# A chunked recurrence: its opening in another order, and its corrections as four column tiles

**Trace summary.** The page is one execution under the profiler, slowest core; times in us unless marked ns, Lnnn a source line. Parts: engine busy times, 40 slices in busy tenths (PEclk is TensorE's granted clock), DMA queues, the critical chain, the costliest instruction groups (busy, mean ns, idle before and its releaser), DMA issues. The chain is left out here.

```text
span 1447.9 us, 28759 instructions
## 1 busy us (share of the span) xinstructions
PE 1291.4 (89%) x11000; PEld 1129.6 (78%) x11000; DVE 733.2 (51%) x2029; ACT 456.3 (32%) x1247; POOL 342.0 (24%) x549
## 2 busy tenths in 40 slices
PE   1079999999999999999945889999999999999999
PEld 0058878888888888888744778889889898889898
DVE  6965665665665644444328644554245534455211
ACT  3123333333332322222123434343334324333211
POOL 5245725726726615400016000000000000000000
PEclk9999999999999999999858899999999999999999
DMA  7354244245244242120044010000100001000000
GB/s 185 65 113 97 56 122 105 59 111 113 60 113 101 57 96 56 53 56 20 11 140 120 1 33 0 11 1 10 42 1 10 11 3 40 10 1 10 10 10 19
DMA packets 115733, 77.13 MB, mean 53 GB/s; under 512 B 80921, under 2 KB 105617, under 8 KB 115601
## 3 DMA queue, kind: packets, MB, share of 16 engines
q1 hardware_dynamic: 115601, 75.30, 21.1%
HBM read 61.12 MB, written 14.16 MB: 52 GB/s over the span
## 5 line engine op out<-in xcount | busy, mean ns | idle before, releaser
L913 PE MATMUL bank<-us,wc 128*128 128x256 f32 x1152 | 156.6, 290 | 4.3 <-DVE qks L1306 4.3
L913 PEld LDWEIGHTS bank<-us,wc 128*128 128x128 f32 x1152 | 146.7, 194 | 5.8 <-DVE qks L1306 4.7
L913 PE MATMUL ybank<-wc,h 128*128 128x320 f32 x864 | 145.4, 315 | 0.0
L913 PEld LDWEIGHTS ybank<-wc,h 128*128 128x128 f32 x864 | 130.7, 191 | 0.2
L1349 DVE SCALAR_TENSOR_TENSOR h<-bank,h 128x512 fp32r<-128x512 f32 x72 | 49.5, 691 | 148.3 <-ACT h L1203 148.2
L1043 PE MATMUL bank<-val,probt 128*128 128x64 f32 x672 | 89.3, 274 | 27.3 <-DVE probt L1394 13.6
L1196 ACT ACTIVATE prob<-sbank,nm 128x128 f32<-128x128 f32 (+5 forms) x84 | 53.4, 635 | 186.1 <-DVE nm L1336 186.1
L1043 PEld LDWEIGHTS bank<-val,probt 128*128 128x128 f32 x672 | 84.4, 195 | 32.4 <-issue 21.3
L299 POOL TENSOR_TENSOR amask<-pack,hm 120x384 f32<-120x384 f32 (+1 forms) x72 | 54.5, 757 | 211.6 <-PE rot L403 211.6
L460 PEld LDWEIGHTS cbank<-stt,phi 120*120 120x120 f32 (+1 forms) x408 | 54.7, 172 | 54.6 <-DVE stt L645 46.6
L645 DVE SCALAR_TENSOR_TENSOR stt<-cbank,total,bd 120x120 f32<-120x120 f32 (+1 forms) x216 | 70.0, 324 | 48.5 <-PE cbank L460 46.9
(11 more groups left out here) (146 smaller groups left out, 2885.4 us busy)
## 6 DMA issues: line engine op xcount, KB each, us to landing
pack<-in_em SPq DMA_DIRECT2D x12, 720.0 KB, 6.2
pack<-in_em SPq DMA_DIRECT2D x18, 480.0 KB, 4.6
rmask<-in_rz SPq DMA_DIRECT2D x48, 180.0 KB, 2.7
vtok<-in_vn SPq DMA_DIRECT2D x6, 640.0 KB, 7.2
out<-yst SPq DMA_DIRECT2D x24, 160.0 KB, 1.9
mats<-tri_scratch SPq DMA_DIRECT2D x6, 512.0 KB, 4.0
invs<-in_ident SPq DMA_DIRECT2D x6, 512.0 KB, 7.1
inv_scratch<-invs SPq DMA_DIRECT2D x6, 512.0 KB, 2.7
```

What stands on the lines that cost most here:

```text
L913: m = nc.tensor.matmul(o, l, rr, start=first and n == 0, stop=last and n == len(pairs) - 1)
```

**Starting point.**

| what | before |
|---|---|
| median of 3 runs | 1453.01 us (1451.75 to 1455.32) |
| the profiled execution | 1449.7 us, span 1447.9 us |
| TensorE matmuls, busy | 1291.4 us, 89% of the span |
| TensorE weight loads, busy | 1129.6 us, 78% |
| VectorE | 733.2 us, 51% |
| ScalarE | 456.3 us, 32% |
| GpSimd | 342.0 us, 24% |

**Computes.**

```python
for t in range(S):
    y[:, :, t] = np.einsum('bhd,bhde->bhe', rt, state)
    Sa = np.einsum('bhde,bhe->bhd', state, at)
    state_decay = state * wt[:, :, None, :] - np.einsum('bhd,bhe->bhde', Sa, bt)
    state = state_decay + np.einsum('bhd,bhe->bhde', vt, kt)
...
x = _moe_ref(x=x, **moe_kwargs)
return _moe2_ref(x=x, **moe2_kwargs)
```

**Change tried.** The corrections of a unit (state times the solved keys) had the four chunk states as weights and 32 columns moving; now the solved keys are the weights, the four chunk results lie in four column tiles, and the states' columns move. The result is then the other way round, so it is turned back in the next tick: one more step in the PSUM order (UT), while one of the two transposes of the solved pair goes. The small matrices are copied out of PSUM by ScalarE without a mask, into 12 staging buffers in place of 4. In the opening, value tokens and values are loaded after the first block's matrices, those matrices are loaded group by group, and the identity blocks early; decays have three buffers in place of two; the zero fills go from GpSimd to ScalarE; the first inversion stands in tick 0 behind the first mask, and the preparation of units 16 to 27 is spread over ticks 0 to 3, three in each.

```diff
-INV0 = -LEAD + 13
+INV0 = 0
 def small_units(k):
-    if 0 <= k < 4:
-        return range(12 + 3 * k, 15 + 3 * k)
+    late = {0: (12, 15), 1: (15, 16), 2: (16, 19), 3: (19, 22), 4: (22, 25)}
...
 def prep_units(k):
-    late = {-LEAD + 11: (12, 16), -3: (16, 18), -2: (18, 20), -1: (20, 22), 0: (22, 25)}
+    late = {-LEAD + 11: (12, 16), 0: (16, 19), 1: (19, 22), 2: (22, 25), 3: (25, 28)}
...
-        fills += [(x, n) for x, n in [("TR", a), ("LV", m), ("L", a)] + [("N", f) for f in small_units(k)] +
+        fills += [(x, n) for x, n in [("TR", a), ("UT", y), ("LV", m), ("L", a)] + [("N", f) for f in small_units(k)] +
...
-        P1, P2, PS, PF, PX, PR = 7, 3, 28, 3, 6, 6
+        P1, P2, PS, PF, PX, PR, PN, PW = 7, 3, 28, 3, 6, 6, 12, 3
...
-            load_vtok(0)
-            for q in range(P2):
-                load_values(q)
...
+                if k == -LEAD + 8:
+                    load_unit_matrices()
+                if k == INV0:
+                    store_inverses(0)
...
+                    if u == 0 and f in (2 * B - 1, 3 * B - 1):
+                        q = f // B - 1
+                        for i in range(q * B, q * B + B):
+                            sp.wait_ge(n_out[i % PN], 16)
+                        load_matrices(0, q, q + 1)
+                    if f == G * B - 1:
+                        for i in range(f - B + 1, f + 1):
+                            sp.wait_ge(n_out[i % PN], 16)
+                        load_matrices(0, G - 1, G)
+                        load_values(0)
+                        load_vtok(0)
+                        load_values(1)
+                        load_values(2)
...
-                        nc.gpsimd.memset(kb[:, :, :, :, :], 0.0).then_inc(zeroed, 1)
-                        nc.gpsimd.memset(tinv[:, :, :], 0.0).then_inc(zeroed, 1)
-                        nc.gpsimd.memset(carry[:, 0, :, :], 0.0).then_inc(zeroed, 1)
...
             def turn_solved(m_):
-                for n in range(2):
-                    m = tr(o[:, n, :], nwu[:, m_ % 2, n, 0:R], ident[:, :])
-                m.then_inc(full, 1)
+                tr(o[0:R, 0:P], nwu[:, m_ % 2, 0, 0:R], ident[:, :]).then_inc(full, 1)
...
             def corrections(s):
-                    m = mm(o[0:R, q], state(s, c), nwut[0:R, s % 2, 0, q], start=True, stop=True)
+                    m = mm(o[q, 0:R], nwut[0:R, s % 2, q], state(s, c), start=True, stop=True)
                 m.then_inc(full, 1)
+            def turn_corrections(y):
+                from_v(("U", y))
+                tr(o[0:R, 0:P], nutk[:, y % 2, 0:R], ident[:, :]).then_inc(full, 1)
...
                 if live(a):
                     turn(a)
+                if live(y):
+                    turn_corrections(y)
...
         # ScalarE
+                if live(y):
+                    cp(nut[0:R, y % 2, :], got(("UT", y))[0:R, 0:P], ACT.Copy).then_inc(free_a, 1)
...
+                for f in small_units(k):
+                    cp(nstage[:, f % PN, 0:nh, :], got(("N", f))[:, 0:nh * C].rearrange("p (j t) -> p j t", t=C), ACT.Copy)\
+                        .then_inc(free_a, 1)
...
+                if k == -LEAD + 12:
+                    zero(tinv[:, :, :].rearrange("p x t -> p (x t)"))
+                    zero(kb[:, :, :, :, :].rearrange("p r x j e -> p (r x j e)"))
+                    zero(carry[:, 0, :, :].rearrange("p x e -> p (x e)"))
...
         # VectorE
                     masked(lmat[:, a % 2, 0:HEADS[g], :], ("L", a), HEADS[g])
-                for f in small_units(k):
-                    v.tensor_tensor(nstage[:, f % RING, 0:nh, :], o, cmask32[:, :].unsqueeze(1).to_broadcast([P, nh, C]),
-                                    ALU.mult).then_inc(free_v, 1)
+                for t in INV_STEPS if k == INV0 else []:
...
-                    v.tensor_tensor(nut[0:R, s % 2, :], got(("U", s))[0:R, 0:P], nwut[0:R, s % 2, 1, :], ALU.add)\
+                    v.tensor_tensor(nutk[:, s % 2, 0:R], got(("U", s))[:, 0:R], nwu[:, s % 2, 1, 0:R], ALU.add)\
```

More of the change, by code:

```diff
@@ L50, in small_units @@
 def small_units(k):
-    if 0 <= k < 4:
-        return range(12 + 3 * k, 15 + 3 * k)
+    late = {0: (12, 15), 1: (15, 16), 2: (16, 19), 3: (19, 22), 4: (22, 25)}
+    if k in late:
+        return range(*late[k])
     n = k + LEAD
@@ L63, in prep_units @@
     n = k + LEAD + 4
-    return range(n, n + 1) if 0 <= n < G * B or 25 <= n < NUNIT else range(0)
+    return range(n, n + 1) if 0 <= n < G * B or 28 <= n < NUNIT else range(0)
 def recurrence(nc, sems, em1, em2, rz, wz, vn, consts, xt_dram, tri_dram, inv_dram):
-    cmask_d, cmask32_d, bd_d, hm_d, id_d, ones_d = consts
+    cmask_d, bd_d, hm_d, id_d, ones_d = consts
     CC = CPB * CW
@@ L78, in recurrence @@
         a, m, s, y = k, k - 1, k - 2, k - 3
-        fills += [(x, n) for x, n in [("TR", a), ("LV", m), ("L", a)] + [("N", f) for f in small_units(k)] +
+        fills += [(x, n) for x, n in [("TR", a), ("UT", y), ("LV", m), ("L", a)] + [("N", f) for f in small_units(k)] +
                   [("RV", a), ("TA", m), ("RU", y), ("ST", s), ("U", s), ("WT", m), ("Y", y)] if live(n)]
-    BY_ACT = ("TR", "LV", "TA", "ST", "WT")
+    BY_ACT = ("TR", "UT", "LV", "N", "TA", "ST", "WT")
     pos = {x: i for i, x in enumerate(fills)}
@@ L106, in recurrence @@
         total = sb("total", [P, G, NBLK, B, CPB])
-        decay = sb("decay", [P, 2, B * CC])
+        decay = sb("decay", [P, PW, B * CC])
         prefix = sb("prefix", [P, 2, CC])
@@ L119, in recurrence @@
         rmask = sb("rmask", [P, PR, 3, P])
-        nstage = sb("nstage", [P, RING, 3, C])
+        nstage = sb("nstage", [P, PN, 3, C])
         kb = sb("kb", [P, RING, 2, 3, 4 * D])
@@ L127, in recurrence @@
         nwu = sb("nwu", [P, 2, 2, 3 * D])
-        nwut = sb("nwut", [P, 2, 2, P])
+        nwut = sb("nwut", [P, 2, P])
         phi = sb("phi", [P, 2, CPB, 3 * D])
@@ L132, in recurrence @@
         snt = sb("snt", [P, 2, CPB, 3 * D])
+        nutk = sb("nutk", [P, 2, 3 * D])
         nut = sb("nut", [P, 2, P])
@@ L135, in recurrence @@
         cmask = sb("cmask", [P, P])
-        cmask32 = sb("cmask32", [P, C])
         bd = sb("bd", [P, 3 * D])
@@ L144, in recurrence @@
         zeroed = sem("zeroed")
-        wz_in = [sem(f"wz_in{i}") for i in range(2)]
+        wz_in = [sem(f"wz_in{i}") for i in range(PW)]
         pack1_in = [sem(f"pack1_in{i}") for i in range(P1)]
@@ L155, in recurrence @@
         chain_full, chain_free = sem("chain_full"), sem("chain_free")
-        n_out = [sem(f"n_out{i}") for i in range(RING)]
+        n_out = [sem(f"n_out{i}") for i in range(PN)]
         mats_in = sem("mats_in")
@@ L192, in load_decay @@
                 R, row = RW[g], H0[g] * D
-                if q >= 2:
-                    sp.wait_ge(scanned, (q - 1) * B)
-                sp.dma_start(decay[0:R, q % 2, :], wz[u, row:row + R, :]).then_inc(wz_in[q % 2], 16)
+                if q >= PW:
+                    sp.wait_ge(scanned, (q - PW + 1) * B)
+                sp.dma_start(decay[0:R, q % PW, :], wz[u, row:row + R, :]).then_inc(wz_in[q % PW], 16)
             def load_keys(q):
@@ L227, in load_tinv @@
                 else:
-                    sp.wait_ge(zeroed, 2)
+                    sp.wait_ge(zeroed, 1)
                 xs = slice(B * H0[g], B * (H0[g] + HEADS[g]))
@@ L236, in _ @@
             load_keys(0)
-            sp.dma_start(hm[0:3 * D, :], hm_d).then_inc(hm_in, 16)
-            sp.dma_start(cmask32[:, :], cmask32_d).then_inc(hm_in, 16)
+            sp.dma_start(hm[:, :], hm_d).then_inc(hm_in, 16)
             load_decay(1)
             load_keys(1)
+            load_decay(2)
             load_keys(2)
@@ L244, in _, with load_matrices, load_unit_matrices, store_inverses @@
             sp.dma_start(ident[:, :], id_d).then_inc(consts_in, 16)
-            load_vtok(0)
-            for q in range(P2):
-                load_values(q)
+            def load_matrices(u, g0, g1):
+                x = slice(B * H0[g0], B * (H0[g1 - 1] + HEADS[g1 - 1]))
+                sp.dma_start(mats[x.start * CPB:x.stop * CPB, :, :], tri_dram[u % 2, x].rearrange("x (c s) t -> (x c) s t", s=C))\
+                  .then_inc(mats_in, 16)
+            def load_unit_matrices():
+                sp.dma_start(invs[:, :, :], id_d[0:C, 0:C].partition_broadcast(P)).then_inc(mats_in, 16)
+            def store_inverses(u):
+                sp.wait_ge(inverted, u + 1)
+                sp.dma_start(inv_dram[u % 2].rearrange("x c s t -> (x c) s t"), invs[:, :, :]).then_inc(inv_out, 16)
+                sp.wait_ge(inv_out, u * 16 + 16)
+                load_tinv(u, 0)
             for k in ticks:
                 y = k - 3
+                if k == -LEAD + 8:
+                    load_unit_matrices()
+                if k == INV0:
+                    store_inverses(0)
                 if live(k + 2):
@@ L252, in _ @@
                 q, b = divmod(k + LEAD + 5, B)
-                if b == 0 and 2 <= q < NG:
+                if b == 0 and PW <= q < NG:
```

(94 more changed lines are left out.)

**Effect.** New time over old: 0.9834, so faster.

The kernel after takes 1428.54 us (median of 4 runs, 1423.62 to 1434.44), the kernel before 1452.38 us (4 runs, 1449.41 to 1455.32): ratio 0.9834, 95% interval 0.9804 to 0.9865, so about 24 us faster. That is outside the forecast range, half a microsecond above its upper end, and a little over half of the forecast gain of 44 us.

The account below looks back on a forecast made before the run. A serial opening chain to about 88 us, then TensorE's queue to about 720 us, were taken to set the end: 1453 − 17 (opening) − 27 (ticks) = 1409 us, range 1394 to 1428.

Parts of the forecast that it names:

- 27 us from the ticks: Steady ticks: cheaper corrections save 36 us of TensorE issue over 72 ticks, counted as 27 for VectorE's little slack.
- 17 from the opening: Opening: 10 us from an earlier inversion plus 12 us behind it, less 5 us given back in ticks 0 to 3.
- The price of the tiled group: Corrections in each tick: 0.20 us, read from a group of eight tiled instructions with 120 columns, against 0.77 before.
- the 10 us for an earlier start of the inversion: Opening: reordered loads, staging buffers, early identity blocks and moved zero fills start VectorE's inversion near 35 instead of 45.40.
- VectorE's little slack: Ticks: VectorE's preparation between last state and output leaves little slack, so 27 of the 36 us are counted.
- 12 us from less work behind it: Between inversion and first solve: masks precede later units' preparation, leaving only the inverse's store and reload, about 7 of 18.8 us.
- 5 us given back in the first ticks: Ticks 0 to 3: three preparations in each load VectorE, costing 5 us.
- The way in which it could have become slower: All 72 ticks: new hop, extra buffer and longer ScalarE order cost 0.8 us each, 58 us, ending at 1458; slower: 0.05.

**Why the prediction was right in its sign and too large.**

**The main cause of the measured gain.** It is the corrections as column tiles: with them alone on the kernel before, the ticks from the one that turns unit 5 (tick 5) to the start of the last unit's (tick 71) took 565.7 us instead of 582.0, as in the full change (566.1), and the kernel 1437.07 us. The opening is the smaller part: with it alone tick 5 began 8.4 us earlier, the ticks stayed at 582.0 us to the tenth, and the kernel took 1446.50 us. In the full change the opening gains 10.5 us up to tick 5 and the ticks 15.9.

**Which steps failed.** Forecast were 27 us from the ticks and 17 from the opening. The price of the tiled group, 0.20 us, left out the gaps on the way into and out of the tiles, and the 10 us for an earlier start of the inversion came to 1.65. Those two make up most of the 20 us that are missing.

**The ticks: mechanism right, size wrong.** The prediction said that TensorE's order is what the tick follows, so that time taken out of it comes off the end; the sign held. It priced the tiled group at 0.20 us in place of 0.77, 36 us in all, and counted 27; the ticks gave 16. What it left out is the gaps at the tiles: in a tick of three heads TensorE loads no weights for 0.16 us ahead of the group and for 0.18 us behind it, so that the group occupies 0.50 us and not 0.20. The row from which I took the 0.20 us showed such a gap itself (0.16 us of issue), and I did not count it. In a three-head tick the group with the gap behind it takes 0.34 us instead of 0.77 (0.43 saved), the gap ahead takes back 0.16, and the extra turn and the transpose that went (about 0.1 each) cancel: 0.27 us or a little more by TensorE's order alone. Of four ticks in a row that took 9.78 us, two went to 9.47; the others went to 9.57 and 9.68, for the next reason. Issuing the four tiled matmuls twice added 0.21 us to the group and no third gap, so the gaps belong to the stay in the tiles and not to the instructions.

**A second limit was already there.** TensorE's outputs go to the PSUM buffer that VectorE's mask of the reads empties. Before the change that mask ended 0.26 to 0.56 us ahead of the outputs in the full three-head ticks; after it, the outputs start 0.04 to 0.09 us behind the mask (ticks between 200 and 480 us), and in the ticks of 9.57 and 9.68 us they come 0.18 and 0.28 us later than TensorE's order would have them. Such delays add up to 4.8 us in ticks 5 to 71. The prediction named VectorE's little slack there and took 9 of the 36 us off for it, more than enough; what it had wrong is the price of the tiles, with which TensorE's order alone gives some 21 of the 36 us (15.9 and 4.8). With one untiled matmul in place of the four tiles (three of the four chunk states left out) both gaps were gone, and yet the ticks took 562.3 us, only 3.8 less: TensorE now waited 4.4 us in 200 for the mask. With the mask put ahead of VectorE's scan as well, the ticks fell by another 4.2 us, and then the reads themselves set the mask's start. What the swap brings with the tiles kept was not measured. The Trainium skill, "TensorEngine Tiling (Array Packing)", section "Performance Considerations", warns that tiling speeds up TensorE but not the emptying of PSUM, which may become the limit; the trace of the kernel after agrees, with outputs 0.18 and 0.28 us late.

**The opening: one of three terms failed.** Forecast were 10 us from an earlier inversion, 12 us from less work behind it, and 5 us given back in the first ticks. Measured: the inversion starts 1.65 us earlier, hardly more than the 1.5 us between two profiles of the old opening (45.40 and 43.89); the way from its end (the store of its result) to the first solve went from 18.8 to 6.2 us (12.6 gained); and from the first solve to tick 5 it takes 39.5 instead of 35.4 us (4.2 given back). The first term failed because the inversion now stands behind unit 0's first mask, which hangs on GpSimd's key scaling and on keys that it waited 11.52 us for, and because its matrices land only at about 40 us: with the inversion put back ahead of that mask it began at 40.2 us, having waited 8.7 us for the matrices. The prediction put the start near 35 without a row for either wait. That earlier start did not make the whole opening shorter: the preparations then stood between the inversion and the first solve again, which came at 83.1 instead of 73.5 us, and tick 5 began 3.5 us later than in the kernel after.

**The way in which it could have become slower did not come about.** The extra hop over VectorE, TensorE and ScalarE costs TensorE 0.10 us for the turn, and in the steady ticks no wait of TensorE for the turned corrections appears.

**What is left between the terms and the end.** With the measured terms the sum is 1452.4 - 10.5 - 15.9 = 1426 us, against a median of 1428.5. The executions of the kernel after spread over 11 us, in step with the granted clock. In the profiled ones 2.9 us more were gained after tick 71, where TensorE's clock fell to 0.50 for the last 10 us instead of 18, and the unchanged mixers took 714.5 us before and 725.4 after. At a like mean clock (0.966, from straight lines through the executions) the change is worth 25.6 us, close to the two terms. Whether the earlier start of the mixers lowers the clock in them by itself stays open: in the other six profiled kernels they took 719.2 to 724.0 us, and the kernel before has but one profile.

**What to carry to other kernels.**

Price a tiled group with the gaps at both its ends, not by the distance between its neighbours: here gaps of 0.34 us came on top of some 0.2 us of work, and it is paid for each stay in the tiles, not for each instruction. Before counting a saving on the leading engine in every tick, look for the next thing that the engine waits for just behind the shortened place, and how far ahead of it that is done: here VectorE's mask had 0.26 to 0.56 us to spare, and a tick shorter by 0.31 us used it up. And work that is moved ahead of a long step brings its own waits along: the mask that was put before the inversion held it back by 3.6 us.

**What the runs showed of the hardware.**

- In the ticks of three heads the tiles of 32 columns are entered and left with 0.16 and 0.18 us in which TensorE loads no weights (granted clock 1.00); with one full-width matmul at the same place both are gone.
- Eight tiled instructions with 120 columns moving cost 0.21 us more when issued again in the same stay.
- One program's time goes with the mean clock that TensorE is granted: 14 executions of the kernel before ran from 1448.0 us at 0.972 to 1456.2 us at 0.964, about 1 us for each 0.001. As the recurrence ran out, the clock fell from 1.00 to 0.50, 18 us ahead of the last output in the profile of before and 10 us ahead of it in that of after.
